# Reordering early loads and GpSimd's work, and giving VectorE the low halves of the last six w_in blocks

## The edit

SyncE issues the three constant loads (alpha, a, b) at unit 5 of the attention, no longer behind the last v. The loads of w_in block 5 and of the last unit's v change places. GpSimd makes the low halves of the first w_out pair behind five w_in blocks, no longer behind eight, and splits blocks 5 to 9 after them. The low halves of w_in blocks 10 to 15 are made by VectorE in the odd steps of the first tile, no longer by GpSimd.

```diff
--- before.py
+++ after.py
@@ -333,19 +333,19 @@
                 load_q(u)
                 if u == UNITS - 1:
                     load_split(4)
-                    load_split(5)
                 load_v(u - 1)
-                if 6 <= u < 10:
+                if u == 5:
+                    sp.dma_start(alpha_sb[:, :], alpha.rearrange("(f p) -> p f", p=P),
+                                 allow_slow_non_contiguous=True).then_inc(consts_loaded, 16)
+                    sp.dma_start(a_sb[:, :], a.unsqueeze(0).to_broadcast([P, 4])).then_inc(consts_loaded, 16)
+                    sp.dma_start(b_sb[:, :], b.unsqueeze(0).to_broadcast([P, 2])).then_inc(consts_loaded, 16)
+                elif 6 <= u < 10:
                     load_split(u - 6)
                 elif u == 10:
                     load_raw(0)
+            load_v(UNITS - 1)
+            load_split(5)
             load_split(6)
-            load_v(UNITS - 1)
-
-            sp.dma_start(alpha_sb[:, :], alpha.rearrange("(f p) -> p f", p=P),
-                         allow_slow_non_contiguous=True).then_inc(consts_loaded, 16)
-            sp.dma_start(a_sb[:, :], a.unsqueeze(0).to_broadcast([P, 4])).then_inc(consts_loaded, 16)
-            sp.dma_start(b_sb[:, :], b.unsqueeze(0).to_broadcast([P, 2])).then_inc(consts_loaded, 16)
 
             for s in range(7, AHEAD):
                 load_split(s)
@@ -836,7 +836,7 @@
 
             def split_lo_part(s):
 
-                dst = w_out[:, w2_slot(s)[0]] if s < FIRST2 else w_in[:, s - FIRST2]
+                dst = w_in[:, s] if s < NF else w_out[:, w2_slot(s)[0]] if s < FIRST2 else w_in[:, s - FIRST2]
                 dve.wait_ge(split_hi, s + 1)
                 nc.vector.tensor_tensor(dst[:, 1, :], staged[:, 2 + s % 2, :], dst[:, 0, :].bitcast(F32),
                                         ALU.subtract).then_inc(split_done, 1)
@@ -849,6 +849,8 @@
                 g0_lo(f)
                 if f % 2 == 0 and f + 2 < NF:
                     w_sums(f // 2 + 1)
+                elif f % 2 and AHEAD + f // 2 < NF:
+                    split_lo_part(AHEAD + f // 2)
             leaky(NF)
             leaky(NF + 1)
             for p in range(GP):
@@ -978,9 +980,8 @@
             def split(s):
 
                 src, dst = staged[:, 2 + s % 2, :], w_in[:, s]
-                if s < AHEAD:
-                    pool.wait_ge(split_loaded[s % 2], 16 * (s // 2) + 16)
-                    pool.tensor_scalar(dst[:, 0, :], src, 1.0, 0.0, ALU.mult, ALU.add).then_inc(split_hi, 1)
+                pool.wait_ge(split_loaded[s % 2], 16 * (s // 2) + 16)
+                pool.tensor_scalar(dst[:, 0, :], src, 1.0, 0.0, ALU.mult, ALU.add).then_inc(split_hi, 1)
                 pool.wait_ge(split_hi, s + 1)
                 pool.tensor_tensor(dst[:, 1, :], src, dst[:, 0, :].bitcast(F32), ALU.subtract
                                    ).then_inc(split_done, 1)
@@ -996,18 +997,16 @@
                     low, high = (wc[p % 2][:, a_, first:last, :] for a_ in (1, 0))
                 pool.tensor_tensor(low, src, high.bitcast(F32), ALU.subtract).then_inc(wc_lo_ready, 1)
 
-            for s in range(AHEAD - 2):
+            for s in range(AHEAD - 5):
                 split(s)
             for i in range(5):
                 wc_lo(0, i)
-            for s in range(AHEAD - 2, AHEAD):
+            for s in range(AHEAD - 5, AHEAD):
                 split(s)
             for p in range(NP):
                 if p + 1 < NP:
                     wc_lo(p + 1, 0)
                     wc_lo(p + 1, 1)
-                if AHEAD + p < NF:
-                    split(AHEAD + p)
                 if p + 1 < NP:
                     for i in range(2, 5):
                         wc_lo(p + 1, i)
```

## The program it belongs to

```python
# retention attention: 2 batches, 8 heads, 768 tokens, head width 64
state = gamma * state + k_t v_t^T
y_t   = scale * q_t state                 # x: 1536 tokens x 512
# first layer, d_ff = 2048
h = x @ w1_in
x = (max(h, 0) + alpha * min(h, 0)) @ w1_out
# second layer, d_ff = 2048
h = x @ w2_in
P = a0 + a1 h + a2 h^2 + a3 h^3
Q = 1 + |b0| |h| + |b1| h^2
out = (P / (Q + 1e-6)) @ w2_out
```

## Where the time went without the edit

| | |
|---|---|
| time, median of 3 runs | 583.97 us (583.84 to 584.44) |
| the profiled execution: its own time, its span | 584.74 us, 583.0 us |
| TensorE matmul busy | 572.9 us (98%) |
| VectorE busy | 359.6 us (62%) |
| ScalarE busy | 362.5 us (62%) |
| GpSimd busy | 261.5 us (45%) |
| granted TensorE clock | 0.9 or more of full speed in all 40 slices |

### One profiled run, no edit

How to read it: one execution, slowest core, us unless ns; L and a number is a source line. 1 busy time by engine, 2 the same in 40 slices (tenths; PEclk the granted TensorE clock), 3 DMA queues, 4 the chain that set the end, 5 groups by cost and what they waited for, 6 DMA issues and landing times.

```text
span 583.0 us, 9300 instructions
## 1 busy us (share of the span) xinstructions
PE 572.9 (98%) x3415; PEld 487.8 (84%) x3415; DVE 359.6 (62%) x561; ACT 362.5 (62%) x645; POOL 261.5 (45%) x219
## 2 busy tenths in 40 slices
PE   8998989999999999999999999999999999999997
PEld 7887768888898999889999788888888888888886
DVE  4877576554747557877576867655555445555544
ACT  3545332433545455555455888887787877787874
POOL 0044786674000000000001678787677776676773
PEclk9999999999999999999999999999999999999999
DMA  9998396655888997567572920000100000100001
GB/s 188 223 234 174 96 349 251 261 218 221 318 326 303 349 314 292 205 212 261 195 245 82 362 107 1 1 1 0 73 0 0 1 0 0 73 1 2 0 1 72
DMA packets 70696, 87.59 MB, mean 150 GB/s; under 512 B 42112, under 2 KB 58752, under 8 KB 67584
## 3 DMA queue, kind: packets, MB, share of 16 engines
q1 hardware_dynamic: 58032, 83.92, 43.2%
q10 hardware_dynamic: 12624, 3.15, 3.0%
HBM read 62.42 MB, written 24.64 MB: 149 GB/s over the span
## 4 chain that ended last, share of the span: by engine, by line
PE 89%; POOL 4%; DMA 3%; SPq 2%; DVE 1%; ACT 1%; issue 0%; POOLq 0%; DVEq 0%
PE bank L1233 22%; PE bank L1120 14%; PE bank L1121 14%; PE bank L1122 14%; PE bank L1166 14%; PE bank L1143 6%; DMA staged<-in_moe_w_in 2%; PE bank L1056 1%; POOL w_in L985 1%; PE bank L1067 1%; DMA raw_k<-in_k 1%; PE bank L1107 1%; PE bank L1174 1%; POOL wc_odd L997 1%; POOL wc_even L997 1%; PE bank L1252 1%
## 5 line engine op out<-in xcount | busy, mean ns | idle before, releaser
L1018 POOL TENSOR_TENSOR upper<-upper,hsq 128x512 f32<-128x512 f32 x48 | 62.2, 1296 | 217.1 <-ACT upper L605 217.1
L1120 PE MATMUL bank<-x_hi,w_in 128*128 128x512 f32 (+1 forms) x384 | 150.5, 392 | 2.5 <-DVE bank L828 1.8
L1121 PE MATMUL bank<-x_lo,w_in 128*128 128x512 f32 (+1 forms) x384 | 149.8, 390 | 0.0
L1122 PE MATMUL bank<-x_hi,w_in 128*128 128x512 f32 (+1 forms) x384 | 149.5, 389 | 0.0
L1233 PE MATMUL bank<-w_out,g_hi 128*128 128x512 f32 x376 | 115.8, 389 | 0.0
L882 DVE SCALAR_TENSOR_TENSOR bank<-bank,guess 128x512 f32<-128x512 f32 (+1 forms) x48 | 33.0, 688 | 97.1 <-ACT guess L622 97.1
L1120 PEld LDWEIGHTS bank<-x_hi,w_in 128*128 128x128 f32 x384 | 72.2, 188 | 18.5 <-DVE bank L828 2.7
L1122 PEld LDWEIGHTS bank<-x_hi,w_in 128*128 128x128 f32 x384 | 72.1, 188 | 15.3
L1121 PEld LDWEIGHTS bank<-x_lo,w_in 128*128 128x128 f32 x384 | 72.3, 188 | 13.6
L1233 PEld LDWEIGHTS bank<-w_out,g_hi 128*128 128x128 f32 x376 | 70.6, 188 | 14.6
L1030 POOL TENSOR_TENSOR g_lo<-g,g_hi 128x512 fp32r<-128x512 f32 x47 | 63.4, 1348 | 28.1 <-ACT g_hi L568 28.1
(11 more groups left out here) (114 smaller groups left out, 910.3 us busy)
## 6 DMA issues: line engine op xcount, KB each, us to landing
wc_even<-kept_combinations SPq DMA_DIRECT2D x8, 1792.0 KB, 7.9
wc_odd<-kept_combinations SPq DMA_DIRECT2D x8, 1792.0 KB, 7.3
staged<-in_moe_w_in SPq DMA_DIRECT2D x32, 256.0 KB, 3.7
staged<-in_moe_w_out SPq DMA_DIRECT2D x32, 256.0 KB, 4.2
kept_combinations<-wc_even SPq DMA_DIRECT2D x4, 1792.0 KB, 6.3
kept_combinations<-wc_odd SPq DMA_DIRECT2D x4, 1792.0 KB, 5.8
kept_w<-w_out SPq DMA_DIRECT2D x13, 512.0 KB, 4.3
w_out<-kept_w SPq DMA_DIRECT2D x13, 512.0 KB, 5.6
```

Of the source, the lines that this page charges most:

```text
L1018: pool.tensor_tensor(upper[:, f % 2, :], upper[:, f % 2, :], hsq[:, :], ALU.mult).then_inc(p_half, 1)
L1120: nc.tensor.matmul(ps, hi, xh, start=kc == 0, stop=False)
L1121: nc.tensor.matmul(ps, hi, xl, start=False, stop=False)
L1122: last = nc.tensor.matmul(ps, lo, xh, start=False, stop=kc == KC - 1)
```

## Measured

New time over old: 1.0126, so slower.

The changed kernel takes 591.71 us (median of 5 runs, 590.02 to 593.22) against 584.44 us for the kernel before in the same comparison: a ratio of 1.0126 with a 95% interval of 1.0107 to 1.0146, or 7.3 us more. The profiled execution took 590.02 us, with a span of 588.3 us, and so is the fastest of the five.

The account below looks back on a forecast made before the run. TensorE was taken to set the time. To 583.97 us came 2.0 us for the rectifier waits, with constants and exchanged loads about even: 586.0 us, between 582.6 and 588.2 us.

Parts of the forecast that it names:

- the mechanism of the order: First layer's early steps: second w_out pair, behind blocks 7 to 9 in SyncE's queue, issued about 68.7 us, landing 3 us later.
- some 2 us lost: First layer's early steps: TensorE's first wait for VectorE's rectifier grows by 3 us, the second, about 0.8 us, disappears.
- I count these as about even: Attention's end: constants leave a 2.06 us hold but enter saturated DMA; block 5 stops competing with last k (0.74 us wait).
- the second wait for the rectifier goes: First layer's early steps: the second of TensorE's two waits for VectorE's rectifier, about 0.8 us, disappears.
- VectorE's six extra low halves find room: On VectorE: its six extra low halves, 0.7 us each, fit into its slack.

## Looking back

### Why the prediction was right and wrong

The prediction was 586.0 us, in a range of 582.6 to 588.2 us, with slower as the likeliest outcome. The direction was right; the measured 591.71 us lies above the range.

**The main cause is GpSimd's new order: the low halves of the first w_out pair ahead of the splitting of blocks 5 to 9.** Made alone, this order took the kernel from 584.15 to 589.57 us, 5.4 us of the 7.3; taken out of the whole change, it brought the time from 591.71 down to 586.51 us. It costs by two paths. On the first, the load of the second w_out pair comes late, as it stands in SyncE's queue behind blocks 7 to 9, whose loads wait for GpSimd's splitting: with the order alone TensorE waited 4.5 us for the leaky rectifier ahead of step 4 of the first layer's first tile, which stands behind that pair's sums, where it had waited 1.0 us. With the constants at their old place the change took 587.49 us, and issuing the second pair ahead of block 7's load there brought it to 584.51 us, so that this path was worth some 3 us there. On the second, GpSimd's low halves run beside VectorE's sums of the first pair, x_lo (the low half of the attention's output) behind these sums comes late, and in two of the three traces with a wait of 2.2 us for it TensorE's clock fell after it.

The traced execution of the whole change, the fastest of its runs, shows the second path and hardly the first. The late constants account for some 3.4 us (read with the constants moved alone, where the first layer's step 0 began at 60.68 us, not 57.24 us), the longer x_lo wait for 2.0 us, and the slower clock for 1.6 us (6.17 us from step 0 to step 1 in place of 4.56 us). Some 1.5 us came back from the two waits for the rectifier. Since TensorE was late by 6.9 us at step 1, it waited only 0.5 us for the late pair.

**Right: the mechanism of the order.** The forecast followed the chain from the first pair's low halves through the splitting of blocks 5 and 7 to the load of the second pair, and let that load be issued at about 68.7 us and land 3 us later than before (with the 3.26 us that it had taken to land, its own terms make 2.8 us). With the order alone it was issued 3.2 us later (69.07 against 65.91 us). In the whole change it was issued 6.2 us later (72.08 us), as the attention was late too.

**Mis-sized: "some 2 us lost" to it.** The order alone cost 5.4 us. Three things were left out. The load also took longer to land (5.4 us in place of 3.3 us, for a reason that stays open): the sums on it began 5.3 us later, not 3. GpSimd's low halves now run beside VectorE's sums of the first pair, and two of these took 1.49 and 1.75 us where they had taken 0.41 and 0.68 us; TensorE waited 2.2 us for the x_lo behind them, where it had waited 0.2 us. And the clock: after its wait of 4.5 us for VectorE's rectifier TensorE was granted half its clock, and the step behind took 8.33 us in place of 5.44 us.

**Wrong: "I count these as about even", of the constants and the exchanged loads.** The constants at unit 5 kept SyncE from issuing the next q until 25.17 us (20.49 before), the transfers ran dry (69 GB/s in place of 273 from 26 to 28 us), and TensorE waited 3.5 us for v. The step that failed was to weigh only the busy DMA engines at the constants' new place, not what their issue does to the in-order queue there. Moved alone they delayed the attention by 3.4 us, and yet the kernel by only 1.0 us (584.97 us), because both later waits for the rectifier then vanished. Beside the rest of the change less comes back: the second wait is gone either way, and the first only shrinks, from 1.7 us with the constants at their old place to 0.5 us. Putting the constants back took 4.2 us off the whole change (591.71 to 587.49 us); in the two traces their delay is 4.2 us at step 0 and still 3.0 us at step 6. Alpha is the one that counts: with alpha alone back, and a and b at unit 5, the first layer began at 57.10 us, on time. Only 2.8 us of the time came back with it (588.93 us), as the late pair then cost a wait of 5.2 us.

**Right: the second wait for the rectifier goes, and VectorE's six extra low halves find room.** In the traced execution of the change the first wait shrank to 0.5 us, since TensorE itself came late, and the second was gone; it also went with the constants moved alone, so a late TensorE is enough for that. The six low halves were put at 0.7 us each and took 1.05 us once and 1.52 or 1.53 us five times. After step 6 nothing was lost even so: 5.42 us late there, 5.3 us at the end.

**What stays open.** The traced execution accounts for 5.3 us; the median lies higher. The five runs had spans of 588.3 to 591.5 us at mean granted clocks of 0.997 to 0.994, and the two longest had 0.994. That fits a further fall of the clock, but only the shortest run has a trace, so it is not shown where. The fall itself goes with the order. With GpSimd's old order the mean clock was 0.999 or 1.000 in every run (33 of the kernel before, 10 with the constants moved alone, 6 with the old order put back into the change); with the new order it was 0.994 to 0.997 in all 18 runs without the moved load. With the second pair's load issued ahead it was 0.996 or 0.997 in 7 of 12 runs (median 584.77 us) and 0.999 or 1.000 in the other five (583.03 us). What the exchange of the loads and VectorE's low halves do by themselves was not tried: with the order they seem to help (587.49 against 589.57 us with the order alone), with the constants they seem to cost 1.5 us (586.51 against 584.97 us); in both comparisons the intervals overlap.

### What to carry to other kernels

When work is put ahead on one engine, follow what its completion releases in an in-order load queue: here blocks wanted much later stood in that queue ahead of the pair that TensorE needed next. A load of many small pieces cost the queue its issue time too, and in a stretch that lives from a steady stream of loads a few microseconds there reached TensorE. Delays on two paths that meet at one engine hide each other; try each alone and both together before adding them.

### What the runs showed of the hardware

- The load of alpha, 8 KB in pieces of 4 bytes, and the two small loads behind it held SyncE's queue from 19.0 to 25.1 us, and from 22 to 28 us the transfer rate was 69 to 127 GB/s, where it had been 189 to 273 GB/s. With alpha at its old place the rate dipped to 106 GB/s for 2 us only, and the next q was issued at 21.84 us.
- VectorE's sum of two SBUF operands (128x256) took 0.41 us alone and 1.49 us beside GpSimd's subtractions; GpSimd's three low halves took 3.66 us in place of 3.23 us. The Trainium skill, on its page "SBUF — State Buffer", section "Who interferes with whom", says that a VectorE instruction with two SBUF inputs contends with a GpSimd instruction that reads SBUF; the trace agrees. It is not always VectorE that pays: with alpha alone back a sum of VectorE's (128x512) kept its 0.68 us and the low half of GpSimd's beside it took 1.69 us in place of 1.29 us.
- TensorE's granted clock fell after single waits of 4.46 and 5.25 us, to 0.50 of full speed (1.2 of 2.4 GHz) in the lowest stretch of 4 us, and matmuls of 0.39 us then took 0.63 us. After a wait of 2.2 us it fell in two traced executions (the whole change, and the change with the constants back) and stayed at 1.00 in a third (the order alone).
